# Two-layer MLP behind a convolution: TensorE's operands at mixed distances from 2048-byte lines

## What was changed

The diff replaces separate operand buffers by six shared ones. `line_0` holds parts at a distance of 0 from a 2048-byte line. The others hold parts at 16, 32, 64, 128 and 256 bytes. In `line_256` the weights `w_out_0` have a row of 2 * D + 4 elements for each chunk, so that every chunk starts 16 bytes further than 1536 bytes after the one before. The instructions, their order and their semaphores are those of before.

```diff
--- before.py
+++ after.py
@@ -92,15 +92,38 @@
         taps = sb("taps", [P, 2, TAPS])
         x_edge = [sb("x_edge0", [P, HALO + HALF])]
         sb("to_line", [P, (LINE - FIRST_FREE % LINE - 64 - 1056) // 4])
-        w_main = [sb(f"w_main{l}", [P, 2, F], F32R) for l in (0, 1)]
-        w_edge = [sb(f"w_edge{l}", [P, 2, F], F32R) for l in (0, 1)]
-        w_out = [sb(f"w_out{l}", [P, CHUNKS, 2 * D], F32R) for l in (0, 1)]
-        op_hi = [[sb(f"op_hi{l}{b}", [P, T], F32R) for b in (0, 1)] for l in (0, 1)]
-        op_lo = [[sb(f"op_lo{l}{b}", [P, T], F32R) for b in (0, 1)] for l in (0, 1)]
-        op_edge = [[sb(f"op_edge{l}{b}", [P, T], F32R) for b in (0, 1)] for l in (0, 1)]
-        op_top = [[sb(f"op_top{l}{b}", [P, T], F32R) for b in (0, 1)] for l in (0, 1)]
-        g_hi = [sb(f"g_hi{i}", [P, T], F32R) for i in range(SLOTS)]
-        g_lo = [sb(f"g_lo{i}", [P, T], F32R) for i in range(SLOTS)]
+        def shared(name, *parts, lead=0):
+
+            buf = ctx.enter_context(nc.sbuf_tensor(name, [P, 2 * lead + sum(math.prod(p) for p in parts)], F32R))
+            first, views = lead, []
+            for p in parts:
+                last = first + math.prod(p)
+                view = buf[:, first:last]
+                views.append(view.rearrange("p (a b) -> p a b", b=p[1]) if len(p) == 2 else view)
+                first = last
+            return views
+
+        MAIN_W, OUT_W, ONE = (2, F), (CHUNKS, 2 * D), (T,)
+        (w_main_0, w_edge_0, w_out_1, op_hi_00, op_lo_00, op_edge_00, op_top_00,
+         op_hi_10, op_lo_10, op_edge_10, op_top_10, g_hi_0, g_lo_0, g_lo_3) = shared(
+            "line_0", MAIN_W, MAIN_W, OUT_W, *[ONE] * 11)
+        w_main_1, op_top_01, op_hi_11, g_lo_1 = shared("line_16", MAIN_W, *[ONE] * 3, lead=4)
+        op_lo_01, op_edge_11, g_hi_1 = shared("line_32", *[ONE] * 3)
+        sb("to_line_64", [P, 8])
+        w_edge_1, op_hi_01, op_lo_11, g_hi_2 = shared("line_64", MAIN_W, *[ONE] * 3)
+        sb("to_line_128", [P, 16])
+        op_edge_01, op_top_11, g_hi_3 = shared("line_128", *[ONE] * 3)
+        sb("to_line_256", [P, 32])
+        g_lo_2, w_out_0 = shared("line_256", ONE, (CHUNKS, 2 * D + 4))
+        w_main = [w_main_0, w_main_1]
+        w_edge = [w_edge_0, w_edge_1]
+        w_out = [w_out_0[:, :, 0:2 * D], w_out_1]
+        op_hi = [[op_hi_00, op_hi_01], [op_hi_10, op_hi_11]]
+        op_lo = [[op_lo_00, op_lo_01], [op_lo_10, op_lo_11]]
+        op_edge = [[op_edge_00, op_edge_01], [op_edge_10, op_edge_11]]
+        op_top = [[op_top_00, op_top_01], [op_top_10, op_top_11]]
+        g_hi = [g_hi_0, g_hi_1, g_hi_2, g_hi_3]
+        g_lo = [g_lo_0, g_lo_1, g_lo_2, g_lo_3]
         x_edge.append(sb("x_edge1", [P, HALO + HALF]))
         stage = [sb(f"stage{i}", [P, 2 * PW + PC * D]) for i in range(AHEAD)]
         x_in = [sb(f"x_in{b}", [P, T]) for b in (0, 1)]
```

## The program it belongs to

```python
w = softmax(weight, axis=-1)                           # 8 heads x 7 taps
x = einsum('hk,bskhg->bshg', w, x_unf)                 # causal, 2 x 4096 tokens, 8 heads x 24
h = x @ moe_w_in;   x = maximum(0.01 * h, h) @ moe_w_out
h = x @ moe2_w_in
g = where(h >= 1, h, where(h <= -1, 0, (h + 1) ** 2 / 4))
out = g @ moe2_w_out
```

## The kernel as it stood

| Quantity | Value |
|---|---|
| Measured time | 1123.68 us (median of 2) |
| Span of the profiled execution | 1122.2 us |
| PE busy | 1117.6 us (100%), 9758 matmuls |
| PEld busy | 1102.8 us (98%), 9758 weight loads |
| DVE busy | 897.8 us (80%) |
| ACT busy | 799.1 us (71%) |
| POOL busy | 53.8 us (5%) |
| Granted TensorE clock, mean | 1.000 |
| Chain that ended last | PE 100% |

### Profiler output for the unedited kernel

One profiled execution on the slowest core, in us unless ns is written; L12 is line 12 of the kernel. 1 busy time (PEld: TensorE's weight loads), 2 busy tenths in 40 slices (PEclk: granted clock), 3 DMA queues, 4 the chain that ended last, 5 costly groups with the idle time before them and its releaser, 6 DMA issues.

```text
span 1122.2 us, 25759 instructions
## 1 busy us (share of the span) xinstructions
PE 1117.6 (100%) x9758; PEld 1102.8 (98%) x9758; DVE 897.8 (80%) x1512; ACT 799.1 (71%) x1476; POOL 53.8 (5%) x86
## 2 busy tenths in 40 slices
PE   9999999999999999999999999999999999999998
PEld 8889999999999999999999999999999999999998
DVE  7888877788778887788878888887788877888665
ACT  6878677586775857768577675866758677686786
POOL 7451000000000000000000000000000000000000
PEclk9999999999999999999999999999999999999999
DMA  6330100101001010010100101010010100100001
GB/s 143 103 76 2 27 4 2 30 2 29 2 1 30 1 30 1 3 28 1 29 1 11 21 1 30 1 15 16 1 30 1 26 6 1 30 1 15 1 1 29
DMA packets 112872, 21.95 MB, mean 20 GB/s; under 512 B 104048, under 2 KB 112752, under 8 KB 112752
## 3 DMA queue, kind: packets, MB, share of 16 engines
q1 hardware_dynamic: 110192, 19.81, 9.6%
q10 hardware_dynamic: 2560, 0.52, 0.2%
HBM read 14.02 MB, written 6.29 MB: 18 GB/s over the span
## 4 chain that ended last, share of the span: by engine, by line
PE 100%; DVE 0%; ACT 0%; issue 0%
PE hidden L506 11%; PE hidden L500 7%; PE hidden L504 7%; PE hidden L502 7%; PE acc_main L570 7%; PE acc_main L574 7%; PE acc_main L572 7%; PE acc_edge L564 7%; PE acc_edge L561 7%; PE acc_main L602 3%; PE acc_main L600 3%; PE acc_main L598 3%; PE hidden L520 3%; PE hidden L522 3%; PE hidden L518 3%; PE hidden L527 3%
## 5 line engine op out<-in xcount | busy, mean ns | idle before, releaser
L786 ACT CAST g_hi<-g 128x512 fp32r<-128x512 f32 x510 | 299.5, 618 | 267.2 <-PE acc_main L602 198.5
L1090 DVE TENSOR_TENSOR g_lo<-g,g_hi 128x512 fp32r<-128x512 f32 x510 | 335.1, 690 | 93.9 <-ACT g_hi L786 89.1
L1084 DVE SCALAR_TENSOR_TENSOR g<-hidden,pre 128x512 f32<-128x512 f32 x256 | 176.7, 690 | 101.5 <-ACT pre L774 96.1
L506 PE MATMUL hidden<-op_edge,w_edge 64*128 64x512 f32 x768 | 255.8, 386 | 0.0
L518 PE MATMUL hidden<-op_hi,w_main 64*128 64x512 f32 x512 | 197.9, 387 | 0.0
L500 PE MATMUL hidden<-op_hi,w_main 64*128 64x512 f32 x512 | 197.9, 386 | 0.0
L522 PE MATMUL hidden<-op_hi,w_main 64*128 64x512 f32 x512 | 197.9, 386 | 0.0
L527 PE MATMUL hidden<-op_edge,w_edge 64*128 64x512 f32 x512 | 197.7, 386 | 0.0
L520 PE MATMUL hidden<-op_lo,w_main 64*128 64x512 f32 x512 | 197.7, 386 | 0.0
L502 PE MATMUL hidden<-op_lo,w_main 64*128 64x512 f32 x512 | 197.7, 386 | 0.0
L504 PE MATMUL hidden<-op_hi,w_main 64*128 64x512 f32 x512 | 197.7, 386 | 0.0
(11 more groups left out here) (143 smaller groups left out, 2784.8 us busy)
## 6 DMA issues: line engine op xcount, KB each, us to landing
x_in<-in_x_dram SPq DMA_DIRECT2D x65, 64.0 KB, 2.2
out_dram<-y_main SPq DMA_DIRECT2D x60, 64.0 KB, 1.8
stage<-in_moe_w_out_dram SPq DMA_DIRECT2D x16, 192.0 KB, 2.9
x_in_edge<-in_x_dram SPq DMA_DIRECT2D x66, 32.0 KB, 1.9
stage<-in_moe_w_in_dram SPq DMA_DIRECT2D x32, 64.0 KB, 2.4
out_dram<-y_edge SPq DMA_DIRECT2D x32, 64.0 KB, 1.8
stage<-in_moe_w_in_dram SPq DMA_DIRECT2D x15, 128.0 KB, 2.4
x_in<-in_x_dram ACTq DMA_DIRECT2D x3, 64.0 KB, 3.3
```

The lines of the kernel that those rows point to most:

```text
L506: done = nc.tensor.matmul(h[:], w_edge[l][top, i - 3, cols], op_edge[l][b][top, :], start=False, stop=False)
L786: nc.scalar.copy(hi_of(n, c)[:], g[c % SLOTS][:]).then_inc(g_hi_ready, 1)
L1090: nc.vector.tensor_tensor(lo_of(n, c)[:], g[c % SLOTS][:], hi_of(n, c)[:].bitcast(F32), ALU.subtract).then_inc(g_lo_ready, 1)
```

## Measured

The kernel now needs 2.2% more time.

The changed kernel took 1148.08 us (1147.55 to 1148.61) against 1123.68 us: ratio 1.0219, 95% interval 1.0194 to 1.0243, or 24.4 us more. The profiled execution has a span of 1146.9 us for 1122.2.

A forecast was written before the change was run, and what follows sets the result against it. The prediction took TensorE's matmul slots to bound the kernel: 1,123.7 us with nothing certain added, plus some 3 us for occasional extra fetches, gave 1,127 us, with a range of 1,114 to 1,162.

The forecast's parts named there:

- TensorE alone sets the time: Nearly the whole run: two streams of matmuls, 4,844 slots of 226.7 ns, 1,098 us of 1,122.2; VectorE and ScalarE have slack.
- No row shows that the distance from a line costs time, so the likeliest time is 1,127 us: TensorE's operand reads: weight slices at different multiples of 512 bytes keep equal slots; within 2% had chance 0.68.
- occasional extra fetches of operands: TensorE's operands that straddle a 2,048-byte line: some 3 us added to 1,123.7 us.
- Slower: the start of an operand off the line costs another 13.4 ns in 58% of the slots, 1,162 us: TensorE's slots: the 13.4 ns beyond 213.3 is operand-start fetching and doubles off the line, 38 us; slower by over 2%: 0.26.
- Faster: mixed starts relieve streams that collide: TensorE's two streams: aligned starts collide, mixed ones remove part of the 13.4 ns a slot; faster by over 2%: 0.06.
- the two streams start at varying distances from each other anyway: Upper and lower matmul streams on TensorE: the reason given for holding the faster case less likely; no size.

## Looking back

### Why the prediction was right in its range and wrong in its likeliest case

The forecast was 1,127 us in a range of 1,114 to 1,162, with 0.68 on a change within 2% and 0.26 on slower by more; measured were 1148.1 us for 1123.7, a ratio of 1.0219 (interval 1.0194 to 1.0243), at the border of the two and more likely above 2%.

The main cause: TensorE's slots became longer because its operands no longer share one distance in memory, taken modulo 512 bytes. A slot is the time from one matmul's start to the next in the same stream, and each of the two streams has 4,844. It went from 226.67 to 231.76 ns, which makes 24.7 us, where 24.4 were measured. The layout's mixture does this and not the distance from a line: with a like mixture, all at multiples of 64 bytes, the kernel took 1148.5 us, and with all operands together at 32, 64 or 256 bytes 1123.1, 1123.6 and 1123.9 us.

- *TensorE alone sets the time.* Right. Its matmuls show no idle time before them after the change either, and the loss is that of the slots. VectorE's and ScalarE's accesses kept their durations (690 and 688 ns, 618 and 618 ns), so shifted buffers cost those engines nothing; the prediction had allowed for a cost there and expected it to be hidden.
- *No row shows that the distance from a line costs time, so the likeliest time is 1,127 us.* This step failed. The argument was that weight slices at different multiples of 512 bytes have equal slots. That is true, but all operands of the kernel before are equal modulo 512, so its trace could show nothing on distances that are not. The absence of a row was taken as a row. The 3 us added for "occasional extra fetches" had no source in the trace; the term measured 24.4 us.
- *Slower: the start of an operand off the line costs another 13.4 ns in 58% of the slots, 1,162 us.* The direction was right, and the range reached up to it; that is why it held 1,148 us, and it was luck, since neither the condition nor the price behind that end of the range stood. The condition: with all moving operands in the middle of the 2048-byte line the kernel took 1123.8 us. The price: no layout measured costs more than 16 cycles, 6.7 ns, a slot on average. In the changed kernel the mean of all slots rose by 12.2 cycles, and the loss isn't bound to the operands moved: matmuls with all their own operands at 0 took 553.8 cycles, the others 556.8, for 544.1 before.
- *Faster: mixed starts relieve streams that collide.* The opposite was measured. With all operands at 0, 32, 64 or 256 bytes the two streams keep a fixed gap (57 ns before, 3 ns in the other three) and slots of 544 cycles; the mixture makes the gap wander from 55 to 193 ns. The remark that "the two streams start at varying distances from each other anyway" was wrong both ways: before the change the gap in time is fixed, and the distances in memory are all multiples of 512 bytes.

Neither kind of operand carries the loss by itself. With the moving operands alone at the new distances the kernel took 1146.5 us, and with the weights alone 1141.3 us. They brought 23.6 and 18.3 us, and both together 24.4. One reading, which no run tests by itself, is that a regular pattern of the two streams is broken by either of them, and the other then has little left to spoil.

What stays open is the mechanism beneath. It was not shown whether the lost cycles arise in the reads of weights, of moving operands, or between the two streams. A steady gap between the streams goes with the fast kernels but isn't enough: with the moving operands alone at 16 bytes the gap is steady too (23 or 24 ns) and slots still average 556 cycles. Not every difference costs: with one weight buffer alone moved, the slots of its chunks at 256 and 272 bytes kept 544.0 cycles beside moving operands at 0. Nor was it tried which differences are harmless, or whether a mixture among the moving operands with weights in step would do less. With all operands at 16 bytes the kernel took 1155.0 us, 16 cycles more a slot, and the gap wanders there too (100 to 195 ns), although they share one distance. So sharing a distance isn't sufficient, and this second effect is unexplained; the changed kernel's time is reached without it, with every operand at a multiple of 64 bytes (1148.5 us), though the distances 128, 192 and 320 of that kernel were never run as shared ones.

### What to carry to other kernels

Where TensorE streams without a break, give all its operands, weights and moving ones, the same start modulo 512 bytes, at one of the distances measured to be free: 0, 32, 64 or 256 bytes. A shared 16 bytes cost 2.9%, and the mixture cost 2.2%. Moving one operand buffer is enough to lose part of this (one weight buffer started at 256 bytes, with rows 16 bytes longer, cost 10.4 us), so look at addresses after every change of the allocation. A trace in which all operands are alike can't say what a layout costs: look for a row where the property in question differs, and widen the range if there is none.

### What the runs showed of the hardware that was not expected

- Addresses of TensorE's operands in SBUF change its rate by up to 3% (544 to 560 cycles a slot of 512 columns), at a granted clock of 1.0 and without a wait that the profile shows. The distance between starts of one stream shows it, or the number of matmuls in a stretch (866 for 886 in 100 us); the busy share is 100% either way.
- 32 bytes is free when weights and moving operands share it (1123.1 us) and costs 32 us when the weights stay at 0 (1155.5 us). 16 bytes costs 32 us when shared (1155.0), the same for the weights alone (1155.0), and 24 us for the moving operands alone (1146.9).
- With the moving operands alone at 16 bytes the slots of both streams repeat over four, near 546, 562, 564 and 552 cycles, in step with each other.
- The Trainium skill, "SBUF — State Buffer", section "Specifications (TRN2)", gives lines of 16 bytes in SBUF. By lines of that size alone, starts at 16 or 32 bytes would be aligned and cost nothing; the runs disagree with that reading by 32 us (all operands at 16 bytes, or the moving ones alone at 32), and the measurement decides. All operands at 32 bytes are free, as by that reading.
